# A fused Fourier transform, feed-forward and expert kernel: token tiles of 384 in place of 512 behind the first sequence

**Trace summary.** One profiled execution on the slowest core, in us unless ns is written; L12 is line 12 of the kernel. 1 busy time (PEld: TensorE's weight loads), 2 busy tenths in 40 slices (PEclk: granted clock), 3 DMA queues, 4 the chain that ended last, 5 costly groups with the idle time before them and its releaser, 6 DMA issues.

```text
span 597.2 us, 9905 instructions
## 1 busy us (share of the span) xinstructions
PE 585.8 (98%) x3356; PEld 511.7 (86%) x3356; DVE 448.8 (75%) x1046; ACT 319.4 (53%) x731; POOL 96.6 (16%) x101
## 2 busy tenths in 40 slices
PE   8999999999999999999999999999998999999996
PEld 4978888888888888888888888888888999999996
DVE  4688888887777688888887767688886777766672
ACT  1674645554546574645554546563647555564450
POOL 0710302020202020202020202020202111011111
PEclk9999999999999999999999999999999999999999
DMA  8429946241510006202010100124103944355000
GB/s 308 160 70 206 395 159 214 86 145 53 187 53 24 2 11 199 96 0 66 2 38 1 35 1 5 30 95 148 32 0 123 385 151 141 134 195 192 32 28 27
DMA packets 42168, 63.14 MB, mean 106 GB/s; under 512 B 4582, under 2 KB 32055, under 8 KB 42108
## 3 DMA queue, kind: packets, MB, share of 16 engines
q1 hardware_dynamic: 38268, 55.88, 28.7%
q0 software_dynamic: 3840, 6.52, 3.1%
HBM read 39.90 MB, written 26.91 MB: 112 GB/s over the span
## 4 chain that ended last, share of the span: by engine, by line
PE 93%; DVE 2%; issue 2%; SPq 1%; DMA 1%; ACT 1%; POOLq 0%; DVEq 0%; ACTq 0%
PE bank L303 71%; PE bank L1407 6%; PE bank L1372 4%; PE bank L1316 3%; PE bank L1328 2%; PE bank L1301 2%; DMA first_partner<-in_x 1%; PE bank L1599 1%; PE bank L1420 1%; DVE xt L958 0%; SPq L496 0%; SPq L485 0%; PE bank L1608 0%; PE bank L1609 0%; PE bank L1612 0%
## 5 line engine op out<-in xcount | busy, mean ns | idle before, releaser
L303 PE MATMUL bank<-k,wv 128*128 128x512 f32 x672 | 162.0, 391 | 0.0
L303 PEld LDWEIGHTS bank<-k,wv 128*128 128x128 f32 x672 | 125.2, 188 | 26.0
L303 PE MATMUL bank<-xk,wk 128*128 128x512 f32 x492 | 121.6, 393 | 0.0
L645 POOL DMA_INDIRECT dispatched<-rows,slot x56 | 59.8, 1069 | 355.5 <-DVE slot L1073 342.7
L303 PEld LDWEIGHTS bank<-xk,wk 128*128 128x128 f32 x492 | 91.0, 188 | 18.2
L776 ACT ACTIVATE relu<-bank 128x512 f32<-128x512 f32 x114 | 67.8, 598 | 71.0 <-PE bank L303 59.3
L1102 DVE TENSOR_TENSOR square<-relu 128x512 f32<-128x512 f32 x113 | 77.8, 690 | 33.0 <-ACT relu L776 26.5
L1097 DVE TENSOR_TENSOR k<-square,k 128x512 fp32r<-128x512 f32 x112 | 76.9, 686 | 2.8 <-ACT k L771 2.8
L771 ACT ACTIVATE k<-square 128x512 fp32r<-128x512 f32 x113 | 70.7, 626 | 13.8 <-DVE square L1102 13.4
L303 PE MATMUL bank<-down_w,he 128*128 128x256 f32 x576 | 72.0, 284 | 0.0
L303 PEld LDWEIGHTS bank<-down_w,he 128*128 128x128 f32 x576 | 70.4, 191 | 0.0
(11 more groups left out here) (151 smaller groups left out, 795.3 us busy)
## 6 DMA issues: line engine op xcount, KB each, us to landing
out_rows<-blank SPq DMA_DIRECT2D x16, 768.0 KB
raw_up<-in_moe_w SPq DMA_DIRECT2D x8, 1024.0 KB, 20.9
raw_down<-in_moe_w SPq DMA_DIRECT2D x8, 1024.0 KB
got<-dispatched SPq DMA_DIRECT2D x16, 409.5 KB, 3.2
x_area<-in_x SPq DMA_DIRECT2D x12, 384.0 KB
y<-in_x SPq DMA_DIRECT2D x9, 384.0 KB
dispatched<-blank SPq DMA_DIRECT2D x1, 3276.0 KB, 19.8
first_partner<-in_x SPq DMA_DIRECT2D x3, 384.0 KB
```

The lines of the kernel that those rows point to most:

```text
L303: done = nc.tensor.matmul(bank, w, x, start=first and i == 0, stop=last and i == len(terms) - 1)
L645: nc.gpsimd.indirect_dma_start(out=slots_dram, out_offset=bass.IndirectOffsetOnAxis(ap=slot[:, g:g + 1], axis=0), in_=rows[:, g, :], in_of ...
```

**Old kernel.**

| what | value |
|---|---|
| time, median of 3 runs | 598.82 us (598.71 to 598.94) |
| span of the profiled execution | 597.2 us |
| TensorE busy | 585.8 us (98%) |
| VectorE busy | 448.8 us (75%) |
| ScalarE busy | 319.4 us (53%) |
| share of TensorE in the chain that ended last | 93% |
| scatters of routed groups (L645) | 56, the last four started at 449.84, 451.12, 452.39 and 453.67 us |
| VectorE busy from 401 to 428 us, a stretch of tiles of the third sequence | 21.79 of 27.00 us |
| TensorE busy in the same stretch | 27.00 of 27.00 us |
| granted TensorE clock in all 40 slices | 9 tenths or more |

**Reference program.**

```python
# x: 4 x 3072 x 256; w_k 256 x 1024; w_v 1024 x 256; w_r 256 x 256; 8 experts
x = fft(fft(x, axis=1), axis=2).real              # per sequence
x_prev = x shifted by one token (zero in front)
xk = mu_k * x + (1 - mu_k) * x_prev
xr = mu_r * x + (1 - mu_r) * x_prev
k = maximum(xk @ w_k, 0)
v = (k * k) @ w_v
x = sigmoid(xr @ w_r) * v                         # 12288 tokens of 256
expert_idx = argmax(x @ w_gate, axis=1)
counts = zeros(8)
for i in range(12288):                            # in token order
    e = expert_idx[i]
    if counts[e] < 384:                           # capacity of each expert
        disp[e, counts[e]] = x[i]; counts[e] += 1
h = maximum(disp[e] @ w1[e], 0)                   # per expert, 256 -> 1024
y = h @ w2[e]                                     # 1024 -> 256
out[i] = gate_w[i] * y[e, pos[i]] for kept tokens, 0 for the others
```

**Modification.** The first sequence keeps six tiles of 512. Each of the other three is cut in eight tiles of 384 (three groups of 128), and every product, elementwise operation and copy of such a tile covers 384 columns. `stage_of` counts from the end of a sequence now: the Fourier work sits in its last three tiles and the pairing in the two before them, as it did. With three groups the rows of a tile go to three PSUM banks, `vb[1]` not among them. The look that may end the walk comes once for each tile as before, so every 384 tokens. The matmuls that count the experts change their order, and `earlier` is applied to a narrower slice. The SyncE register that held the scatter count is loaded in another way.

```diff
-TILES = SEQ // TOK
-NTILE = BATCH * TILES
+NARROW = 3 * P
+TILES = [SEQ // TOK] + [SEQ // NARROW] * (BATCH - 1)
+NTILE = sum(TILES)
 NTOK = BATCH * SEQ
+PLACES = [(b, t) for b in range(BATCH) for t in range(TILES[b])]
+WIDTH = [SEQ // TILES[b] for b, t in PLACES]
+OFFSET = [t * (SEQ // TILES[b]) for b, t in PLACES]
+GROUPS_IN = [w // P for w in WIDTH]
+GROUPS_BEFORE = [sum(GROUPS_IN[:n]) for n in range(NTILE + 1)]
...
-PAIRING, PAIRING2, STEP1, STEP2, STEP3 = TILES - 5, TILES - 4, TILES - 3, TILES - 2, TILES - 1
+PAIRING, PAIRING2, STEP1, STEP2, STEP3 = 5, 4, 3, 2, 1
...
     def may_be_full(n):
 
-        return n * TOK >= SLOTS
+        return GROUPS_BEFORE[n] * P >= SLOTS
+
+    def rows_banks(m):
+
+        return tb if GROUPS_IN[m] == GRP else [tb[0], tb[1], lb]
+
+    def rows_order(m):
+
+        return [GROUPS_IN[m] - 1] + list(range(GROUPS_IN[m] - 1))
...
     def stage_of(n):
 
-        return n % TILES if n < NTILE - TILES else None
+        b, t = PLACES[n]
+        return TILES[b] - t if b < BATCH - 1 else None
...
-                    for g in range(GRP):
+                    for g in range(GROUPS_IN[m]):
                         nc.gpsimd.indirect_dma_start(
...
-                    nc.scalar.activation(relu[:, f % 2, :], up_bank(n, f)[:, :], ACT.Relu).then_inc(hb_drained, 1)
+                    nc.scalar.activation(relu[:, f % 2, 0:WIDTH[n]], up_bank(n, f)[:, 0:WIDTH[n]], ACT.Relu).then_inc(hb_drained, 1)
...
-                    nc.vector.tensor_tensor(square[:, f % 2, :], relu[:, f % 2, :], relu[:, f % 2, :], ALU.mult).then_inc(square_ready, 1)
+                    nc.vector.tensor_tensor(square[:, f % 2, 0:WIDTH[n]], relu[:, f % 2, 0:WIDTH[n]], relu[:, f % 2, 0:WIDTH[n]], ALU.mult).then_inc(square_ready, 1)
...
-                    for back in range(GRP + 1):
-                        done = mm(counts, (ones if back else earlier)[:, :], padded[:, GRP - back:2 * GRP + 1 - back, :].rearrange("p g e -> p (g e)"),
-                                  start=back == 0, stop=back == GRP)
-                    done.then_inc(counts_full, 1)
+                    count = GROUPS_IN[m]
+                    for back in range(1, count + 1):
+                        mm(counts[:, 0:(count + 1) * EXPERTS], ones[:, :], padded[:, GRP - back:GRP + count + 1 - back, :].rearrange("p g e -> p (g e)"),
+                           start=back == 1, stop=False)
+                    mm(prefix_of(m), earlier[:, :], onehot_of(m).rearrange("p g e -> p (g e)"), start=False, stop=True).then_inc(counts_full, 1)
...
-                    product(pe, hb[f % 2][:, :], [(wk[:, 0, h, cut], wk[:, 1, h, cut], xk[:, 0, h, :], xk[:, 1, h, :]) for h in range(DH)]
+                    product(pe, hb[f % 2][:, 0:WIDTH[n]], [(wk[:, 0, h, cut], wk[:, 1, h, cut], mixed_in(xk, 0, h, n), mixed_in(xk, 1, h, n)) for h in range(DH)]
                             ).then_inc(hb_full, 1)
...
-                        done = product(pe, vb[h][:, :], [(wv[:, 0, f, cut], wv[:, 1, f, cut], k2_at(0, f), k2_at(1, f))],
+                        done = product(pe, vb[h][:, 0:WIDTH[n]], [(wv[:, 0, f, cut], wv[:, 1, f, cut], k2_at(0, n, f), k2_at(1, n, f))],
                                        first=f == 0, last=f == FT - 1)
```

More of the change, by code:

```diff
@@ L386, in keep_warm_with, with k2_at @@
         return done
-    def k2_at(part, f):
-        return k2[:, part, f % K2S, :]
+    def k2_at(part, n, f):
+        return k2[:, part, f % K2S, 0:WIDTH[n]]
     def halves_of(row):
@@ L396, in may_be_full, with prefix_of, total_of, onehot_of @@
     def may_be_full(n):
-        return n * TOK >= SLOTS
+        return GROUPS_BEFORE[n] * P >= SLOTS
[3 more added lines that the diff above has]
+        return [GROUPS_IN[m] - 1] + list(range(GROUPS_IN[m] - 1))
+    def prefix_of(m):
+        return counts[:, 0:GROUPS_IN[m] * EXPERTS]
+    def total_of(m):
+        return counts[:, GROUPS_IN[m] * EXPERTS:(GROUPS_IN[m] + 1) * EXPERTS]
+    def onehot_of(m):
+        return padded[:, GRP:GRP + GROUPS_IN[m], :]
     def walk(eng, before, after, last, leave):
@@ L429, in stage_of, with next_sequence, opens, closes @@
     def stage_of(n):
-        return n % TILES if n < NTILE - TILES else None
+        b, t = PLACES[n]
+        return TILES[b] - t if b < BATCH - 1 else None
+    def next_sequence(n):
+        return PLACES[n][0] + 1
+    def opens(n):
+        return PLACES[n][1] == 0
+    def closes(n):
+        b, t = PLACES[n]
+        return t == TILES[b] - 1
+    UP0_FROM = 2
+    def up0_piece(n):
+        b, t = PLACES[n]
+        return t - UP0_FROM if b == 0 and t >= UP0_FROM else None
     phase1.close()
@@ L524, in _ @@
                 sp.reg_mov(sent, 0)
-                first = sp.alloc_register("first_need_sp")
                 load_weights()
@@ L544, in first_rows @@
                     sp.wait_ge(need_known, needed_at(n))
-                    sp.load(first, first_need[0:1, n:n + 1])
-                    sp.wait_ge(scattered, sp.snap(first, min_val=16 * GRP, max_val=16 * GRP * NTILE))
+                    needed = sp.value_load(first_need[0:1, n:n + 1], min_val=16 * GROUPS_IN[0], max_val=16 * GROUPS_BEFORE[NTILE])
+                    sp.wait_ge(scattered, needed)
                     sp.dma_start(got[0][:, :, :].rearrange("p s r -> p (s r)"),
@@ L557, in after @@
                 def after(n):
-                    if stage_of(n) == 0:
+                    if opens(n) and stage_of(n) is not None:
                         for c in range(len(CHUNKS)):
                             sp.wait_ge(hb_full, n * FT + c + 2)
-                            load_x(n // TILES + 1, c)
+                            load_x(next_sequence(n), c)
                         sp.reg_add(loads, loads, 32)
@@ L750, in high_part, with rows_out @@
                     act.wait_ge(raw_ready, len(MIXED) * n + k + 1)
-                    nc.scalar.activation(high[:, 0, h, :], raw[:, h, :], ACT.Copy).then_inc(x_high, 1)
+                    nc.scalar.activation(high[:, 0, h, 0:WIDTH[n]], raw[:, h, 0:WIDTH[n]], ACT.Copy).then_inc(x_high, 1)
                 def scores_out(m):
                     act.wait_ge(rows_free, m + 1)
[L755 to L761, removed]
+                    for k, g in enumerate(rows_order(m)):
+                        act.wait_ge(rows_full, GROUPS_BEFORE[m] + k + 1)
+                        nc.scalar.activation(halves_of(rows[:, g, :])[:, :, P:SPLIT], halves_of(rows_banks(m)[g])[:, :, P:SPLIT], ACT.Copy).then_inc(scores_copied, 1)
+                def rows_out(m, part=slice(None)):
+                    for g in rows_order(m)[part]:
+                        nc.scalar.activation(halves_of(rows[:, g, :])[:, :, 0:P], halves_of(rows_banks(m)[g])[:, :, 0:P], ACT.Copy).then_inc(row_copied, 1)
                 def route(m):
                     scores_out(m)
-                    rows_out(GROUPS)
+                    rows_out(m)
                 def square_high(n, f):
@@ L793, in before @@
                         scores_out(n - 1)
-                        rows_out(GROUPS[0:2])
+                        rows_out(n - 1, slice(0, 2))
                         hidden(n, 0)
-                        rows_out(GROUPS[2:])
+                        rows_out(n - 1, slice(2, None))
                         hidden(n, 1)
@@ L800, in before @@
                         hidden(n, 3)
-                    if n % TILES == 0:
+                    if opens(n):
                         gates(n)
@@ L807, in gates @@
                         act.wait_ge(r_full, n * DH + h + 1)
-                        nc.scalar.activation(gate_r[:, h, :], rb[h][:, :], ACT.Sigmoid).then_inc(gated, 1)
+                        nc.scalar.activation(gate_r[:, h, 0:WIDTH[n]], rb[h][:, 0:WIDTH[n]], ACT.Sigmoid).then_inc(gated, 1)
                 def after(n):
-                    seq, stage = n // TILES + 1, stage_of(n)
-                    if n % TILES:
+                    seq, stage = next_sequence(n), stage_of(n)
+                    if not opens(n):
                         gates(n)
@@ L846, in after @@
                         mirrors(seq, 3)
-                    if seq == 1 and PAIRING2 <= n <= STEP3:
-                        up0_part(n - PAIRING2)
+                    if up0_piece(n) is not None:
+                        up0_part(up0_piece(n))
                     hidden(n, 7)
@@ L1016, in first_dft @@
                     dve.wait_ge(near_edge_in, 32)
-                    difference(0, 1, 0)
-                    mix(0, OPENING[2], 0)
+                    difference(1, 0)
+                    mix(OPENING[2], 0)
                     low_part(OPENING[1], 0, 1)
                     low_part(OPENING[2], 0, 2)
-                    mix(0, OPENING[3], 0)
+                    mix(OPENING[3], 0)
                     low_part(OPENING[3], 0, 3)
@@ L1033, in step @@
                         dve.wait_ge(route_step, m * ROUTE_STEPS + k[0] + 1)
-                    shifted = rows[:, :, P:SPLIT]
+                    count = GROUPS_IN[m]
```

(76 more changed lines are left out.)

69 lines of the change are left out of this document (34 added, 35 removed).

**Effect.** Faster: a run takes 1.0% less time than it did.

The changed kernel takes 592.97 us (median of 5, 592.66 to 593.27) against 598.82 us: ratio 0.9900, 95% interval 0.9889 to 0.9911. It is 5.9 us faster; 7.5 us were forecast, and the time lies in the range.

The account below looks back on a forecast made before the run. TensorE was taken to bound the walk: 9 us less for its tiles and 1 us for matmuls ahead of the ending look, 10 us less, minus 2.5 us of new waits, gave 591.3 us, range 587.5 to 596.0.

Parts of the forecast that it names:

- How many tiles run: Walk over the tiles: last expert fills within tokens 6657 to 6784; eight wide tiles become ten narrow, 256 tokens drop out.
- The strongest way to slower: Walk's end: last expert fills behind token 6912, an eleventh narrow tile of about 20 us, near 611 us; chance of slower 0.08.
- TensorE's time for the columns: Matmuls of the walk's tiles: 196 us become 187 us, 9 us less; 18 matmuls ahead of the ending look 1 us cheaper.
- What comes back: Routing chains in narrow tiles, behind less TensorE work: 0.2 to 0.3 us of new TensorE waits each, 2.5 us in all.
- VectorE as the new bound: Narrow tiles: over 1 us of waits each, bringing the time only back to 599 us; chance of within 0.2%: 0.03.

**Why the prediction was right.**

The prediction said 591.3 us (587.5 to 596.0); 592.97 were measured, against 598.82 before. The main cause of the gain is that the walk over the tiles ends 256 tokens earlier; part of that is lost again because a narrow tile costs more for each token. Its points:

- **How many tiles run: right, and the main cause of the gain.** The prediction read from the sizes of the scatter's DMA packets that the last expert fills between tokens 6657 and 6784, so that ten tiles of 384 behind the first sequence (6912 tokens in all) do instead of eight of 512 (7168). The profile after has 54 scatters for 56, and its packets point to the same 128 tokens: the last scatter, of the tokens 6785 to 6912, has all its 48 packets below 512 bytes. At the old price of 52.0 ns for each token (26.64 us for an inner tile of 512), 256 tokens are 13.3 us. With the second sequence put back to tiles of 512, so that the same 6912 tokens were routed with only two narrow tiles, the kernel took 586.24 us: 12.6 us below the 598.82 us. That is the saved tokens almost undiluted, and it shows that the narrow tile is no gain in itself.
- **The strongest way to slower: rightly seen, priced 4 us too low.** An eleventh narrow tile was put at 611 us; made to run one more tile, the kernel took 615.33 us (one run). The tile took 20.8 us where about 20 were said, 1.1 us went to a wait for an expert's rows that was not foreseen, and the changed kernel itself lay 1.7 us above the forecast; the last 0.7 us are not traced.
- **TensorE's time for the columns: right.** Matmuls of 0.227 us (512 columns) and 0.173 us (384) gave 9 us less for the ten narrow tiles, 10 us with the matmuls issued ahead of the last look (the branch on the fill of the emptiest expert that may end the walk). With the new waits covered an inner narrow tile takes 20.46 us and the wide one 26.64, so 8 x 26.64 - 10 x 20.46 = 8.5 us. Even so the narrow tile is dearer than the 19.98 us that three quarters of a wide one are: its matmuls take 0.1735 us where three quarters of 0.2267 are 0.170, 0.4 us for 108 of them. Covering the waits thus doesn't replace the wide tiles: that kernel took 591.20 us, the one with two wide sequences 586.24. The Trainium skill, in "TensorE: Matmul & The Clock Gate", section "Back-to-back issue gap", gives N/2.4 + 2.5 ns as the spacing of an isolated matmul at the higher clock, by which I estimate 216 and 162.5 ns here, and says that a stream of matmuls with weight loads comes closer together, 131 ns at 512 columns. The trace disagrees with both: its stream takes about 11 ns more than the formula at either width, and the measurement decides.
- **What comes back: the mechanism right, the size too small.** The prediction took 2.5 us for new TensorE waits, because each routing chain of short steps now stands behind less TensorE work. That is the mis-sized term. A narrow tile loses 0.35 us to the routing chain (20.81 us with the chain uncovered, 20.46 covered), which is 3 us over nine tiles (2.7 us measured over the eight of them that run to their end). The two tiles that carry the pairing of the next sequence take 20.98 and 21.12 us instead of 20.81, 0.5 us more together, and rounding the matmul terms up took another half. That makes 1.5 of the 1.7 us by which the forecast gain of 7.5 us exceeded the measured 5.9.
- **What the loss hangs on: not what I believed after the result.** The trace showed TensorE waiting for the expert choice ahead of the matmuls that count each expert's tokens, 0.53 us in each of nine tiles. With the counts moved behind two more matmuls that wait disappeared, yet the kernel took 592.68 us, not apart from 592.97, and its ten narrow tiles only 0.8 us less: the chain goes on behind the count, over the sum of the counts and its minimum to the look, at which TensorE's queue loads the fill and branches, and it stood still there instead. With the looks at the ten narrow tiles before the last one (tiles 6 to 15) left out alone, 593.93 us, no gain either. With both, 591.20 us, and 2.7 us less for the ten tiles. The whole chain from the first fan matmul (the small products that open the routing) to the work behind the branch must be covered by TensorE work: about 4.7 us (416.29 to 420.98 us in the kernel with the later counts), beside which a narrow tile has 4.2 us of its own (fan 1.34, ten matmuls 1.74, counts 0.12, six gate matmuls 1.04). In the wide tile the fill is known 4.40 us after the first fan matmul, which with the same 0.79 us for load and branch makes an estimated 5.2 us, and there TensorE has 5.5.
- **VectorE as the new bound: not seen.** Its operations shrink to 0.81 only, and its total stays (449.3 us for 448.8), but in the inner tile it still waits 1.4 us for the last `down` product. The Trainium skill, in "VectorE: DVE Perf Modes", section "The TRN2 errata — SBUF-src ops pay a fixed extra latency per instruction", gives (N + 151)/0.96 ns for an fp32 add of two tensors and states it for 512 and 2048 elements: 691 ns at 512, where the trace has 690. Carried over to 384 it is an estimate of 557 ns, and the trace has 0.56 us.

The code rewritten for the change is neutral: an inner wide tile takes 26.64 us in it as in the kernel before. With all tiles at 512 it took 599.38 us, 1.0013 times the kernel before (that kernel also counted later, which gives nothing there).

Left open: the medians of the two kernels without early looks lie 0.9 to 1.0 us above what their tiles say. In the profiled executions 0.6 us of it stands at the end of the walk: from the first fan matmul of tile 16 to the last TensorE wait's end they need 11.76 and 11.81 us, the changed kernel 11.18. TensorE's queue loads the fill for the first time there, in 0.48 us where the changed kernel's loads take 0.30 in the median; what makes the rest is not shown.

**What to carry to other kernels.**

Where the data decides when a loop of tiles ends, first find where in the last tile the end falls: the rounding up to a whole tile is worth its full price, here 13.3 us for 256 tokens, and a narrower tile is wanted only where the loop may end, not on all the way there, as the kernel with two narrow tiles at 586.24 us shows. Where that is depends on the data: those two tiles were placed knowing it. A smaller tile leaves serial chains of short operations nearly as long as they were (3.26 for 3.73 us here) and shrinks the work that hides them more (2.73 for 3.58 us). If a wait is moved and nothing comes back, look for the next dependence of the same chain, a branch on a loaded value among them, before giving the chain up.

**What was not expected of the hardware.**

In the profiled execution of the kernel without looks before tile 16 (595.18 us; its other three runs took 593.85 to 593.95) TensorE's clock fell once, at the start of the expert part. Stretches of 3.7 us behind the last TensorE wait there: from and to, us, busy time of TensorE, its weight loads, VectorE, ScalarE and GpSimd, then the granted clock (1.00 is 2.4 GHz), DMA share and GB/s. First of this kernel, then of the one that also counts later:

```profile
449.50:453.20 3.70, 3.70 (x12) 3.70 (x13) 1.12 (x3) 0.80 (x2) 0.00 (x0) 0.54 0.76 227
447.28:450.98 3.70, 3.70 (x12) 3.70 (x13) 1.19 (x3) 0.80 (x2) 0.00 (x0) 0.54 0.76 240
```

and then of the changed kernel:

```profile
449.10:452.80 3.70, 3.70 (x21) 3.70 (x22) 2.41 (x6) 1.90 (x5) 0.00 (x0) 1.00 0.78 227
```

At 0.54, close to the lower level of 1.2 GHz, 12 matmuls fit where 21 did. TensorE had stood for 1.84 and 1.89 us right before the two falls, for 1.51 us in the changed kernel and 1.73 us in the kernel before, where the clock stayed. Nine matmuls short are some 1.6 us at 0.174 us each, an estimate, beside the 1.3 us between the first execution and its neighbours and the 1.8 us between the second (592.97 us) and the median of its kernel. That the fall makes these differences is argued from the matmuls alone: the mean granted clock of the first execution, 0.997, is also that of a neighbour of 593.90 us. A short wait at such a place can thus cost about as much again.
